# A linear-attention and two-expert kernel: new places in the schedule, score copies on ScalarE, some work moved between engines

**Profiler page.** The page is one execution under the profiler, slowest core; times in us unless marked ns, Lnnn a source line. Parts: engine busy times, 40 slices in busy tenths (PEclk is TensorE's granted clock), DMA queues, the critical chain, the costliest instruction groups (busy, mean ns, idle before and its releaser), DMA issues.

```text
span 1022.0 us, 19784 instructions
## 1 busy us (share of the span) xinstructions
PE 909.8 (89%) x8468; PEld 766.5 (75%) x8468; DVE 503.9 (49%) x786; ACT 371.0 (36%) x687; POOL 42.8 (4%) x54
## 2 busy tenths in 40 slices
PE   5587879579969896989698989999999999999997
PEld 4486857467857685768486878788888888888886
DVE  4758837872768266826782643445222121212222
ACT  2412364335433542355234433566222222222221
POOL 1301000100010001000100000000000000000000
PEclk8698879799989998999898999999999999999999
DMA  9626065007111511061102000321102020100001
GB/s 219 131 65 209 26 173 98 1 14 106 47 15 20 96 48 18 16 101 43 22 14 41 34 1 1 140 107 31 63 1 63 3 59 9 54 15 17 22 10 31
DMA packets 75367, 55.78 MB, mean 55 GB/s; under 512 B 55056, under 2 KB 63760, under 8 KB 74768
## 3 DMA queue, kind: packets, MB, share of 16 engines
q1 hardware_dynamic: 74704, 53.34, 21.7%
q10 hardware_dynamic: 576, 1.18, 0.7%
HBM read 41.81 MB, written 12.68 MB: 53 GB/s over the span
## 4 chain that ended last, share of the span: by engine, by line
PE 48%; DVE 2%; issue 1%; ACT 1%; DVEq 0%; ACTq 0%
PE bank L1411 10%; PE bank L1409 10%; PE bank L1410 10%; PE bank L1153 6%; PE bank L1155 5%; PE bank L1154 5%; PE bank L1121 1%; PE bank L1087 1%; PE bank L1126 0%; ACT x_hi L742 0%; DVE gated L994 0%; DVE x_lo L988 0%; PE bank L1105 0%; PE bank L1093 0%; DVE state L972 0%
## 5 line engine op out<-in xcount | busy, mean ns | idle before, releaser
L1379 DVE TENSOR_TENSOR product<-bank,a_copy 128x512 f32<-128x512 f32 x48 | 33.2, 692 | 226.0 <-PE bank L1411 226.0
L773 ACT ACTIVATE g_hi<-gated 128x512 fp32r<-128x512 f32 x96 | 60.7, 632 | 203.4 <-DVE gated L994 203.4
L1153 PE MATMUL bank<-x_hi,w_in_hi 128*128 128x512 f32 x288 | 118.9, 413 | 9.4 <-DVE gated L994 7.2
L1153 PE MATMUL bank<-g_hi,w_out_hi 128*128 128x512 f32 x288 | 120.7, 419 | 1.7 <-DVE g_lo L999 1.7
L1154 PE MATMUL bank<-x_lo,w_in_hi 128*128 128x512 f32 x288 | 115.5, 401 | 0.0
L1155 PE MATMUL bank<-x_hi,w_in_lo 128*128 128x512 f32 x288 | 115.3, 400 | 0.0
L1154 PE MATMUL bank<-g_lo,w_out_hi 128*128 128x512 f32 x288 | 115.1, 400 | 0.0
L1155 PE MATMUL bank<-g_hi,w_out_lo 128*128 128x512 f32 x288 | 115.1, 400 | 0.0
L1409 PE MATMUL bank<-y_hi,w_hi 128*128 128x512 f32 x288 | 113.7, 395 | 0.0
L1410 PE MATMUL bank<-y_lo,w_hi 128*128 128x512 f32 x288 | 113.6, 395 | 0.0
L1411 PE MATMUL bank<-y_hi,w_lo 128*128 128x512 f32 x288 | 113.6, 394 | 0.0
(11 more groups left out here) (126 smaller groups left out, 1466.3 us busy)
## 6 DMA issues: line engine op xcount, KB each, us to landing
v_rows<-in_v_dram SPq DMA_DIRECT2D x96, 48.0 KB, 2.3
middle<-middle_out SPq DMA_DIRECT2D x6, 768.0 KB, 3.8
f_raw<-in_f_logit_dram SPq DMA_DIRECT2D x44, 96.0 KB, 3.2
w_rows<-in_moe_w_dram SPq DMA_DIRECT2D x8, 512.0 KB, 10.3
kq_raw<-in_k_dram SPq DMA_DIRECT2D x40, 96.0 KB, 4.6
kq_raw<-in_q_dram SPq DMA_DIRECT2D x40, 96.0 KB, 3.3
out_dram<-out_rows SPq DMA_DIRECT2D x10, 384.0 KB, 4.1
w_in_raw<-in_moe_w_in_dram SPq DMA_DIRECT2D x3, 1024.0 KB, 8.3
```

Of the source, the lines that this page charges most:

```text
L773: nc.scalar.activation(g[0][:, i % RING], gt[:, i % GATED], ACT.Copy).then_inc(sems["g_hi"], 1)
L1153: nc.tensor.matmul(o, w[0], b[0], start=first, stop=False)
L1379: nc.vector.tensor_tensor(pf[:, f % RING], b_bank[f % 2][:, 0:GROUP], af[:, f % 2], ALU.mult)\
```

**Timings so far.**

| | before |
|---|---|
| time, median of 3 | 1024.08 us (1019.37 to 1025.57) |
| time of the profiled execution | 1023.75 us |
| its span | 1022.0 us |
| TensorE busy (matmul) | 909.8 us, 89% |
| VectorE busy | 503.9 us, 49% |
| ScalarE busy | 371.0 us, 36% |
| GpSimd busy | 42.8 us, 4% |
| TensorE busy, 0 to 200 us | 145.5 us of 200 |
| TensorE busy, 200 to 650 us | 398.4 us of 450 |
| TensorE busy, 650 to 1022 us | 365.9 us of 372 |
| VectorE and ScalarE busy, 450 to 500 us | 29.2 and 23.3 us of 50 |
| mean granted TensorE clock | 0.948 of full speed |

**Computes.**

```python
# B, H, S, D = 4, 8, 768, 48; all float32
f = 1.0 / (1.0 + np.exp(-f_logit))
for t in range(S):
    state = f[:, :, t, :, None] * state + np.einsum('bhd,bhe->bhde', k[:, :, t], v[:, :, t])
    y[:, :, t] = np.einsum('bhd,bhde->bhe', q[:, :, t], state)
x = y.transpose(0, 2, 1, 3).reshape(B * S, H * D)        # 3072 x 384
h = x @ w_in                                             # 384 x 2048
g = np.where(h >= 1, h, np.where(h <= -1, 0.0, (h + 1) ** 2 / 4.0))
x = g @ w_out                                            # 2048 x 384
out = (((x @ w1) * (x @ w2)) @ w3) @ w_last              # 384 x 1024, 1024 x 1024, 1024 x 384
```

**Modification.** Every table of places has new numbers. ScalarE, with plain copies over the rows of each block, writes the scores of levels 1 and 2 that VectorE copied under masks; masks are made for level 0 only. ScalarE issues the loads of w3's rows 4 to 7, each after the cast of the rows that it replaces. Unit 0 makes its two diagonal products last and all its products on VectorE; later units leave one or two products to GpSimd, which also makes one of the 16 low parts of a unit and half of those of w_last. At odd positions ScalarE does the attention's copies before the expert's cast. The wait of a unit's first two ramps on the low parts of the unit before is split.

```diff
@@ -18,7 +18,6 @@
 SPANS = (1, 2, 4)
 RING, GATED, SLOTS, STATES = 3, 2, 2, 3
 JOIN_PARTS = 4
-GPSIMD_PIECES = ()
 HEAD_ROWS = 64
 GROUP = 512
 BEFORE_TURN, BEFORE_JOIN = {0: 40, 1: 12}, 12
...
@@ -226,7 +233,7 @@
 
 
         ROUND = 2 * T1
-        FIRST, LAST = -60, ROUND * (UNITS - 1)
+        FIRST = -60
 
 
         main_steps = [("x", n) for n in range(STEPS)] + [("k", n) for n in range(4)] + [("tot", 0)]
@@ -236,30 +243,26 @@
         main_steps += [(kind, n) for n in range(LEVELS) for kind in ("q_next", "k_next")]
 
         MAIN_AT = {
-            None: (26, 27, 28, 29, -4, -4, -3, -3, -4, -2, -2, -1, -1, 2, 6, 9, 12, 12, 15, 15, 14, 19, 16, 18, 22, 24,
-                   2, 2, 6, 6, 9, 9),
-            0: (48, 49, 50, 51, 11, 12, 13, 14, 11, 15, 16, 17, 18, 20, 24, 28, 32, 33, 36, 37, 35, 41, 38, 40, 44, 46,
-                20, 20, 24, 24, 28, 28),
-            1: (27, 28, 29, 30, 2, 2, 3, 3, 2, 4, 4, 5, 5, 7, 10, 13, 16, 16, 19, 19, 18, 22, 20, 21, 24, 25,
-                7, 7, 10, 10, 13, 13),
+            None: (29, 29, 29, 30, -5, -4, -3, -3, -4, -2, -2, -1, -1, 3, 6, 9, 13, 14, 17, 18, 15, 20, 17, 18, 22, 24, 3, 3, 6, 6, 9, 9),
+            0: (51, 51, 53, 54, 15, 15, 16, 18, 16, 19, 20, 22, 22, 24, 27, 31, 35, 36, 39, 41, 38, 44, 41, 43, 46, 50, 24, 24, 27, 27, 31, 31),
+            1: (28, 29, 30, 31, 4, 4, 4, 4, 1, 6, 6, 6, 6, 8, 8, 14, 17, 18, 20, 21, 18, 23, 21, 22, 25, 26, 8, 8, 11, 13, 14, 15),
         }
-
         LEAF_AT = {
-            None: (8, 8, 11, 11, 11, 13, 15, 15, 18, 18, 20, 20, 12, 12, 13, 16, 16, 19, 19, 21, 21, 14, 17, 22),
-            0: (3, 4, 5, 5, 5, 6, 8, 8, 10, 10, 10, 10, 11, 11, 11, 11, 12, 16, 18, 20, 22, 7, 9, 10),
-            1: (14, 20, 24, 24, 24, 29, 33, 33, 40, 40, 45, 45, 28, 28, 30, 36, 37, 43, 44, 47, 48, 32, 39, 51),
+            None: (8, 8, 14, 14, 14, 16, 18, 18, 21, 21, 23, 23, 15, 15, 16, 19, 19, 22, 22, 24, 24, 17, 20, 25),
+            0: (4, 2, 7, 18, 18, 7, 8, 9, 15, 18, 18, 18, 18, 21, 21, 21, 21, 21, 21, 23, 23, 7, 9, 10),
+            1: (24, 27, 32, 31, 31, 32, 35, 35, 37, 37, 40, 40, 31, 32, 32, 35, 35, 39, 39, 41, 42, 33, 35, 43),
         }
-        ON_VECTOR_FIRST, ON_VECTOR = (0, 1, 2, 3, 4), tuple(range(9))
-        LAST_AT = 13
-        JOIN_AT = (10, 14, 19, 19, 21, 22, 23, 23, 25, 25, 26, 27, 27, 29, 29, 30, 31, 31, 33, 34, 35, 37, 36, 37, 38, 39,
-                   39, 41, 42, 43, 43, 44, 45, 45, 46, 46, 47, 48, 49, 50)
-        PIECE_AT = (40, 42, 44, 52, 53, 54, 61, 63, 65, 67, 70, 73, 77, 81)
+        ON_VECTOR = {None: (0, 1, 2, 3, 4, 5, 6, 8,), 0: (0, 1, 2, 3, 4, 5, 6, 7, 8,), 1: (0, 1, 2, 3, 4, 6, 7,)}
+        LAST_ON_VECTOR, GPSIMD_LOWS, GPSIMD_PIECES = (0, 1, 2, 3,), (6,), ()
+        LAST_AT = 15
+        JOIN_AT = (10, 16, 18, 19, 22, 23, 20, 23, 23, 24, 24, 25, 29, 31, 32, 32, 28, 32, 33, 33, 34, 32, 36, 38, 39, 40, 36, 40, 42, 42, 43, 44, 44, 45, 45, 46, 46, 46, 47, 47)
+        PIECE_AT = (45, 45, 50, 58, 60, 63, 63, 65, 67, 67, 67, 73, 77, 86)
         main_places = sorted((ROUND * (u - 1) + at if u else FIRST + at, n, u)
                              for u in range(UNITS) for n, at in enumerate(MAIN_AT.get(u, MAIN_AT[None])))
 
         def main_at(pos):
 
-            return [(main_steps[n], u) for at, n, u in main_places if at == pos]
+            return [(main_steps[n], u) for at, n, u in main_places if at // 1 == pos]
 
         takes = [(u, main_steps[n]) for at, n, u in main_places if n < on_tensor]
 
@@ -312,7 +315,7 @@
 
         def leaf_at(pos):
 
-            return [(leaf_steps[n], u) for at, n, u in leaf_places if at == pos]
+            return [(leaf_steps[n], u) for at, n, u in leaf_places if at // 1 == pos]
...
@@ -398,15 +401,20 @@
 
         def on_vector(u, n):
 
-            return n in (ON_VECTOR_FIRST if u == 0 else ON_VECTOR)
+            return n in ON_VECTOR.get(u, ON_VECTOR[None])
 
         def wait_made(eng, u, n):
 
+            done = made_order(u)[:made_order(u).index(n) + 1]
             for vector in range(2):
                 count = sum(on_vector(unit, m) == vector for unit in range(u) for m in range(PIECES))
-                count += sum(on_vector(u, m) == vector for m in range(n + 1))
+                count += sum(on_vector(u, m) == vector for m in done)
                 if count:
                     eng.wait_ge(made[vector], count)
+
+        def made_order(u):
+
+            return [*range(2, PIECES), 0, 1] if u == 0 else [*range(PIECES)]
 
         def last_piece(span):
 
...
@@ -423,6 +431,8 @@
             c, i = leaf_pieces[n]
             if c == 0:
                 wait(eng, "q_in", u, per_unit["q_in"])
+                if u == 0:
+                    wait(eng, "k_in", u, per_unit["k_in"])
             elif c == 1:
                 wait(eng, "entered", u, 1)
             else:
@@ -438,7 +448,7 @@
             if c == 0:
                 j = i * LANE // 2
                 on.tensor_tensor(to.rearrange("p (a j d) -> p j a d", a=2, d=D), plain(raw_q(u))[:, j:j + LANE // 2],
-                                 padded(kn, j, LANE // 2), ALU.mult).then_inc(got, 1)
+                                 padded(kn, j, LANE // 2) if u else plain(first_k)[:, j:j + LANE // 2], ALU.mult).then_inc(got, 1)
             elif c == 1:
                 on.tensor_tensor(to.rearrange("p (a b d) -> p b a d", a=2, d=D), spread(qn, 1, 2, 8), spread(kn, 0, 2, 8),
                                  ALU.mult).then_inc(got, 1)
...
@@ -504,6 +514,24 @@
             if u or not end:
                 wait_made(eng, u, last_piece(SPANS[n]))
             scaled(on, kn, early_k if u == 0 and end else None, SPANS[n], 0, sems["scaled_k"])
+
+        def low_part(eng, on, i, u):
+            wait(eng, "g_hi", u, i + 1)
+            on.tensor_tensor(g[1][:, i % RING], gt[:, i % GATED], g[0][:, i % RING].bitcast(F32), ALU.subtract)\
+                .then_inc(g_lo[i not in GPSIMD_LOWS], 1)
+
+        def low_last(eng, on, vector):
+            for n in range(T2 // 2):
+                if (n in LAST_ON_VECTOR) == vector:
+                    eng.wait_ge(wl_hi, n + 1)
+                    hi, lo, raw_ = (w[:, 2 * n:2 * n + 2, :].rearrange(flat) for w in (*wl, wl_raw))
+                    on.tensor_tensor(lo, raw_, hi.bitcast(F32), ALU.subtract).then_inc(wl_lo[vector], 1)
+
+        def wait_last(eng, n):
+            for vector in range(2):
+                count = sum((m in LAST_ON_VECTOR) == vector for m in range(n))
+                if count:
+                    eng.wait_ge(wl_lo[vector], count)
 
         block = ctx.enter_context(nc.Block())
 
...
@@ -576,9 +604,7 @@
                 sp.sem_inc(middle_free, 1)
 
             def load_w3(t):
-                if t >= 4:
-                    sp.wait_ge(turned, 2 * (t - 3))
-                sp.dma_start(w3s[:, t % 4], w3[t * P:(t + 1) * P, :]).then_inc(w3_in[t % 4], 16)
+                sp.dma_start(w3s[:, t], w3[t * P:(t + 1) * P, :]).then_inc(w3_in[t], 16)
 
             load_leaf(sp, 0, f_logit, f_raw, "f_in", (0,))
             load_leaf(sp, 0, k, first_k, "k_in", (0,))
@@ -589,18 +615,14 @@
             sp.dma_start(wl_raw[:], w_last.rearrange("(t p) n -> p t n", p=P)).then_inc(w_last_in, 16)
             for t in range(1, 4):
                 load_w3(t)
+            load_rows(0)
             load_k(1)
-            load_rows(0)
             load_f(1)
-            load_w3(4)
             keep_leaf(0)
             load_q(1)
-            load_w3(5)
             place_leaf(0)
             for kk in range(KD):
                 sp.dma_start(wi_raw[:, kk], w_in[kk * P:(kk + 1) * P, :]).then_inc(w_landed[kk], 16)
-            for t in range(6, T2):
-                load_w3(t)
             for t in range(T2):
                 sp.wait_ge(joined_ev, t + 1)
                 sp.dma_start(w_joined[:, t], joined_rows(t)).then_inc(joined_out, 16)
...
@@ -677,9 +698,13 @@
                     scale_keys(pool, nc.gpsimd, u, n)
 
             make_masks()
-            for pos in range(FIRST, LAST):
+            for pos in range(FIRST, ROUND * UNITS):
+                if pos >= 0 and pos % ROUND % 2 == 0 and pos % ROUND // 2 in GPSIMD_LOWS:
+                    low_part(pool, nc.gpsimd, pos % ROUND // 2, pos // ROUND)
                 for step, u in leaf_at(pos):
                     leaf(step, u)
+                if pos == FIRST + LAST_AT:
+                    low_last(pool, nc.gpsimd, False)
                 for n in pieces_at(pos):
                     if n in GPSIMD_PIECES:
                         low_weights(pool, nc.gpsimd, n)
...
@@ -692,7 +717,19 @@
 
             def main(step, u):
                 kind, n = step
-                if kind in ("tot", "k", "q", "krow", "y", "x"):
+                if kind == "level" and n:
+
+                    c = BLOCK[n]
+                    wait(act, "level_mm", u, n + 1)
+                    wait(act, "masked", u, 2 * n)
+                    rows = [r for r in range(P) if r % (2 * c) == 0]
+                    for r in rows:
```

(83 more changed lines are left out.)

**After the run.** Run time went down by 6.7%.

| | before | after |
|---|---|---|
| time, median of 3 | 1024.08 us | 953.82 us (952.85 to 955.54) |
| ratio, with its 95% interval | 1 | 0.9326 (0.9274 to 0.9378) |
| span of the profiled execution | 1022.0 us | 951.1 us |
| TensorE busy | 909.8 us | 894.9 us |
| VectorE, ScalarE, GpSimd busy | 503.9, 371.0, 42.8 us | 481.2, 398.8, 52.9 us |

What follows compares the result with a forecast made beforehand. TensorE's idle time before 650 us, about 106 us, was taken as the most that could be won. The terms -15 - 2 - 2 + 5 = -14 us made 1024 into 1010 us, in a range of 996 to 1028 us.

Steps and rivals of the forecast that it cites:

- The order on ScalarE, -15 us: 225 to 650 us: ScalarE's attention copies ahead of the cast win half of TensorE's 30.6 us key-row wait, -15 us.
- w3's rows, -2 us: First part: ScalarE issuing w3's later rows may save a quarter of TensorE's 8.0 us wait, -2 us.
- The score copies, +5 us: Six units: copies on ScalarE lengthen each score chain by 1.6 us, 9.6 us in all, half hidden, +5 us.
- The case against: Each unit: ScalarE's score copies hold up ramp and cast, some 3 us six times, 1042 us; slower by over 1%: 0.11.
- The diagonal products, -2 us: Start: two products at 0.95 us each leave the path to the first scaled keys (9.8 us wait), -2 us.

**Why the prediction was wrong.**

The change took 70 us off, 1024 to 954 us; I had forecast 14 us, in a range down to 996 us. The direction was right, the size was not. 54 us came from the middle part of the span, from ScalarE's first to its last copy of a unit's result (five units of the first expert, 462 us before and 408 us after), 17 us from the first part ahead of it, and nothing from what follows.

**Main cause of the outcome.** The new places of units 2 to 5, the numbers in two table rows, take 53 us off by themselves (969 us). ScalarE's copies ahead of its cast at odd positions take another 11 us, and ScalarE instead of SyncE issuing w3's later rows (with one swap in SyncE's list that was not tried apart) another 10 us. The new places of the first part bring nothing without these two (973 us against 969). All places, that order and that issue together gave 952.0 us, the whole of the change. The score copies, GpSimd's share and the order of the diagonal products are worth nothing that could be told from zero in the new places.

**The step that failed: the places were not priced.** I read the diff's moved work term by term and gave the tables, which are its larger part, no term at all. In the five middle units TensorE stood idle for 43.8 us and nearly all of it went: 3.6 us are left. Three kinds of stop can be read from the old tables and rows, and each got shorter when its places alone were moved:
- two key-row transposes at one place share a bank, so TensorE stands from the first to ScalarE's copy of it, up to 8.0 us; 13 for 12 and 16 for 15 took 17 us off;
- the transposes of x stood before or at the unit's last `up` product, which ScalarE's copy of x must wait for. ScalarE waited 24.8 us for it, with ramps and casts behind in its queue; places 29 and 30 left 4.7 us of that and took 21 us off;
- VectorE entered the leaf stage three places after the k copy, before q was there, and idled 17.5 us in front of a queue with the expert's gates in it; three places later took 11 us off.

Together these three took 41 us off, a little less than their sum of 49.

**The order on ScalarE, -15 us.** I had counted half of the 30.6 us that TensorE waited for ScalarE's key rows as won by putting the attention's copies ahead of the cast. The order alone took 20 us off, 15.1 us of them in the middle part, so mechanism and term were near. That the half fitted is partly luck: the wait itself fell by 22 us, and other waits grew. The error was to take this wait as belonging to the order alone. It is a meeting of three queues: VectorE's late gate, ScalarE's cast in front of the copy, and TensorE's second transpose in the same bank. Any of the three shortens it (30.6 us fell to 8.5 us by the order, to 16.7 us by the split pairs, to 21.7 us by the later leaf steps), and the order with the places ends it. In the new places the order is worth 11 us.

**The clock was left out of the sum.** I counted idle time as the most that could be won. In the middle units TensorE's busy time fell by another 13.7 us with the same products. A stop of 7.8 us, and the turn of a unit, where TensorE was busy 1.5 of 4 us between short waits, were each followed by products at 1.2 GHz, 0.43 us apart instead of 0.23 us. Idle time saved of 40.2 us brought 53.9 us, so a third more than the waits say. The largest share of it that one edit gave sits at the turns: with the transposes of x alone moved, idle time fell by 10.6 us and busy time by 7.2 us; with the key-row pairs alone split by 13.6 and 2.9 us; with ScalarE's order alone by 13.8 and 1.3 us; with the leaf steps alone later by 6.5 and 0.2 us.

**w3's rows, -2 us:** measured 10 us, by taking it out of the kernel after (964 us) and by adding it last to the kernel before (962 to 952 us). I took a quarter of the wait in the old order, 8.0 us. In the new order of the joins the same loads on SyncE make it 17.7 us. The price of a part has to be taken in the schedule that it will stand in.

**The score copies, +5 us:** their durations were right (0.59 and 1.01 us against 0.59 and 1.06 us forecast), their effect was not. In the old places they make the kernel 0.7% faster, in the new ones they change nothing (953.6 us with them on VectorE, 953.8 us on ScalarE). ScalarE had the room, busy 224 of 408 us in the middle part, and TensorE was busy 404.6 and 404.7 us of it with the copies on either engine. The case against, that they hold up ramp and cast and cost 18 us, did not happen.

**The diagonal products, -2 us:** the wait for the first scaled keys did shrink, from 11.1 to 8.2 us when only that order differs, but the time is the same within the intervals, 954.4 and 953.8 us. A wait's length misled here: the keys came only 0.8 us sooner (27.1 instead of 27.9 us from the start), and the rest of the 2.9 us is that TensorE came 2.0 us later to the wait in that execution, because it waited longer for w3's first row (3.4 instead of 1.5 us) and its transposes took 0.9 us more. 0.8 us is less than these runs can tell from zero.

What stays open: which of the other moved places of units 2 to 5 bring their 13 us, and how much of the 46 us of idle time in the first part can still be won. The largest waits there are 9.0 us for VectorE's k_cols, 8.2 us for the first scaled keys, 7.2 us for ScalarE's key rows and 3.4 us for w3's rows.

**What to carry to other kernels.**

When a diff is mostly a table of places, the table is the change: take TensorE's waits, follow each back through the queue that held up the releasing instruction, and ask of every table entry on that way whether it moves. Where stops are followed by products at half clock, price them above their length; here 40 us of idle time were worth 54 us, and more of the surplus came where several short waits stood close together (7 us) than with the single long stops (3 us). Look for an instruction in an in-order queue that waits for something later than what stands behind it (a copy that waits for a unit's last product, a load in a list behind a reduction, a cast in front of a copy that TensorE needs): here moving such entries was worth nearly all of the 70 us, and moving computing from one engine to another nothing that could be told from zero.

**What the runs showed of the hardware.**

After a stop of TensorE of 7.8 us its granted clock was at half, 0.50 in the 1.8 us behind it; after 4 us in which it was busy 1.5 us it was 0.71 in the next 4 us. In the middle part of the kernel after, with 404.7 of 408.3 us busy, it stayed at 1.00. The Trainium skill, "TensorE: Matmul & The Clock Gate", section "HAM oscillation — how this bites in real kernels", tells of a kernel whose waits for loads throttle the array again and again. This trace agrees for waits on other engines: before the change, between 240 and 600 us in stretches of 10 us, the granted clock fell below 1.00 at six places, at three long key-row stops and at three turns of a unit.

GpSimd took 1.29 us for the low part of a 128x512 tile that VectorE does in 0.69 us, and 1.84 us for a product of 128x768 that takes VectorE 1.08 us in the same part; neither showed in the time (the middle part took 408.3 us with them on GpSimd and 408.6 us without):

```profile
L520 DVE TENSOR_TENSOR g_lo<-gated,g_hi 128x512 fp32r<-128x512 f32 x75 | 51.7, 689 | 42.3 <-ACT g_hi L810 42.2
...
L463 DVE TENSOR_TENSOR products<-q_leaf,k_leaf 128x768 f32<-128x768 f32 x9 | 9.4, 1078 | 0.0
...
L520 POOL TENSOR_TENSOR g_lo<-gated,g_hi 128x512 fp32r<-128x512 f32 x5 | 6.4, 1289 | 271.3 <-ACT g_hi L810 271.3
L463 POOL TENSOR_TENSOR products<-q_leaf,k_leaf 128x768 f32<-128x768 f32 x3 | 5.5, 1842 | 28.3 <-DVE leaf_scores L931 28.3
```

An operation's time on ScalarE out of PSUM went by its elements for each partition here, not by its partitions: a copy of 16x512 took 588 ns, a ramp of 128x512 594 ns and a copy of 32x1024 1014 ns.
